# A gated recurrence, a spatial gating block and routed attention on one core: a new order for all engines, low parts on VectorE, early composites, swapped key halves

**Trace summary.** How to read it: one execution, slowest core, us unless ns; L and a number is a source line. 1 busy time by engine, 2 the same in 40 slices (tenths; PEclk the granted TensorE clock), 3 DMA queues, 4 the chain that set the end, 5 groups by cost and what they waited for, 6 DMA issues and landing times.

```text
span 680.8 us, 16183 instructions
## 1 busy us (share of the span) xinstructions
PE 603.7 (89%) x6834; PEld 499.7 (73%) x6834; DVE 311.8 (46%) x735; ACT 230.5 (34%) x508; POOL 283.8 (42%) x383
## 2 busy tenths in 40 slices
PE   0668998999888998999988998999978997999898
PEld 0554677888766777888866777988866777998665
DVE  8552545564436335564336325564326323323451
ACT  2213355111336335111326336211326433123462
POOL 7343674342327334442227424442226424223380
PEclk9999898999989998999979999999989998999999
DMA  7293330233010010333010010330000010000001
GB/s 233 56 278 107 107 98 18 68 83 80 1 59 1 21 40 2 83 83 81 0 59 1 21 39 4 82 81 2 1 1 0 21 39 0 1 1 1 0 2 59
DMA packets 39303, 32.63 MB, mean 48 GB/s; under 512 B 28800, under 2 KB 35584, under 8 KB 39104
## 3 DMA queue, kind: packets, MB, share of 16 engines
q1 hardware_dynamic: 39232, 31.60, 16.4%
HBM read 27.07 MB, written 4.52 MB: 46 GB/s over the span
## 4 chain that ended last, share of the span: by engine, by line
PE 73%; DVE 13%; ACT 6%; issue 3%; DMA 2%; POOL 1%; SPq 1%; ACTq 0%; DVEq 0%
PE tb L944 32%; PE sA L944 25%; PE ob L944 8%; PE sB L944 5%; DVE nmax L877 5%; PE tb L1116 4%; ACT late L717 2%; DMA OT<-in_wout_t 1%; DVE X L784 1%; DVE bst L837 1%; DVE pt L789 1%; ACT pt L662 1%; POOL VK L560 1%; ACT RU L717 1%; ACT outb L724 1%
## 5 line engine op out<-in xcount | busy, mean ns | idle before, releaser
L944 PE MATMUL tb<-w_hi,VK 128*128 128x384 f32 x240 | 71.9, 359 | 5.4 <-POOL VK L560 5.4
L611 POOL TENSOR_SCALAR rr<-rs 128x2 f32<-128x2 f32 x48 | 10.7, 224 | 129.6 <-DVE wins L824 65.4
L944 PEld LDWEIGHTS tb<-w_hi,VK 128*128 128x128 f32 x240 | 45.7, 195 | 7.0 <-issue 5.9
L877 DVE TENSOR_REDUCE nmax<-sA 128x1 f32<-128x640 f32 (+3 forms) x48 | 32.0, 708 | 39.3 <-PE sA L944 39.3
L587 POOL TENSOR_TENSOR rstd<-ve,mhalf 128x1 f32<-128x1 f32 x24 | 13.3, 555 | 85.5 <-DVE ve L846 85.5
L837 DVE BATCH_NORM_STATS2 bst<-pt 128x6 f32<-128x512 f32 x24 | 16.7, 694 | 65.6 <-ACT pt L662 65.6
L944 PE MATMUL sA<-w_hi,VK 128*128 128x384 f32 x144 | 42.9, 356 | 0.8 <-issue 0.8
L944 PE MATMUL tb<-w_lo,VK 128*128 128x384 f32 x120 | 41.6, 347 | 0.0
L602 POOL TENSOR_TENSOR GQ<-RU,GQ 128x384 fp32r<-128x384 f32 x16 | 16.5, 1029 | 46.7 <-ACT GQ L690 46.7
L613 POOL TENSOR_TENSOR rr<-rr,mone 128x2 f32<-128x2 f32 x48 | 34.1, 710 | 4.0
L944 PE MATMUL tb<-wo_sb,OT 128*128 128x320 f32 x96 | 31.9, 456 | 3.4 <-DVE OT L887 1.9
(11 more groups left out here) (215 smaller groups left out, 1638.7 us busy)
## 6 DMA issues: line engine op xcount, KB each, us to landing
qkT<-in_qkT SPq DMA_DIRECT2D x48, 160.0 KB
KVN<-in_kvN SPq DMA_DIRECT2D x24, 320.0 KB, 4.5
Y<-in_oN SPq DMA_DIRECT2D x4, 960.0 KB, 5.1
stage<-in_weights SPq DMA_DIRECT2D x10, 384.0 KB, 6.6
out<-outb SPq DMA_DIRECT2D x24, 160.0 KB, 1.8
late<-in_wcat SPq DMA_DIRECT2D x1, 1158.0 KB, 7.5
RL<-rows_scratch SPq DMA_DIRECT2D x48, 12.0 KB
OT<-in_wout_t SPq DMA_DIRECT2D x1, 768.0 KB, 9.7
```

Of the source, the lines that this page charges most:

```text
L877: V.tensor_reduce(nmax[:, n:n + 1], scores_of(x, e), AX.X, ALU.max, negate=True).then_inc(max_ready, 1)
L944: return nc.tensor.matmul(out, lhsT, rhs, start=start, stop=stop, **kw)
```

**Starting point.**

- time, median of 3: 687.9 us
- profiled execution's own time: 682.67 us
- its span: 680.8 us
- TensorE (PE) busy: 603.7 us, 89%
- weight loads (PEld) busy: 499.7 us, 73%
- VectorE (DVE) busy: 311.8 us, 46%
- ScalarE (ACT) busy: 230.5 us, 34%
- GpSimd (POOL) busy: 283.8 us, 42%
- chain that ended last: PE 73%, DVE 13%, ACT 6%

**Task.**

```python
# 1. recurrence over t, per batch and head (then sigmoid output gate)
m_new = max(f[t] + m, i[t])
C = exp(f[t] + m - m_new) * C + exp(i[t] - m_new) * outer(v[t], k[t])
n = exp(f[t] + m - m_new) * n + exp(i[t] - m_new) * k[t]
y[t] = sigmoid(o[t]) * (C @ q[t]) / max(abs(n @ q[t]), 1)
# 2. spatial gating, x is (4, 768, 320)
h = relu(x @ w_in); u, v = h[..., :512], h[..., 512:]
v_n = (v - mean(v)) / sqrt(var(v) + 1e-6)
x2 = (u * (w_spatial @ v_n + b_spatial)) @ w_out
# 3. four attention experts of width 64, causal, the two best per token mixed
logits = x2 @ w_gate                       # top 2 of 4, softmax over these
ye = softmax(causal(scale * (x2 @ wq[e]) @ (x2 @ wk[e]).T)) @ (x2 @ wv[e]) @ wo[e]
```

**Patch.**

`RAMP` and the functions that generated a batch's order are replaced by two word lists, which all engines follow (a word with + belongs to the next batch). The evictions have one word for both engines, and the scaling of keys has a word of its own, `kw`. The low parts of v, of the weights and of the composites move from GpSimd to VectorE; the composites' low parts read PSUM, and their raw copies go. The first two composites stand ahead of the lists, in banks of their own, and the loads of their operands, of the first output gate and of the weights are issued by ScalarE. For the second four heads the two 64-key halves of each chunk are swapped in DRAM, and so are the decay columns of the keys; the products change their quarter of the array accordingly. The weights times values then write two banks, are added to T in four parts, and wait for the carried state first.

```diff
-RAMP = """D0 w0 S0 D1 w1 O0 S1 D2 w2 O1 S2 D3 w3 O2 S3 c0 D4 O3 c1 xt0 xt1 xt2 w4 v0 S4 D5 w5 v1 w6 O4 u0 S5 c2 v2 w7 u1
-O5 u2 w8 c3 xt3 xt4 xt5 u3 w9"""
+RAMP = """w0 kw0 kw1 D0 S0 w1 O0 D1 S1 w2 kw2 O1 D2 kw3 S2 w3 D3 O2 S3 w4 D4 xt0 xt1 xt2 O3 kw4 u0 S4 w5 v0 D5 O4 u1 kw5 u2 S5
+w6 w7 u3 O5 v1 v2 xt3 xt4 xt5 w8 c2 w9 v3 v4 v5 u4 u5 vend c3"""
+BATCH = """v3 v4 u1 kw0+ v5 u2 D0+ u3 vend u4 u5 S0+ sp0.0 sp0.1 O0+ kw1+ sig+ kw2+ D1+ sp1.0 S1+ sp1.1 sp2.0 D2+ O1+ sp2.1
+gated0 sp3.0 S2+ sp3.1 gated1 gated2 sp4.0 gated3 u6 sp4.1 sp5.0 gated4 D3+ O2+ sp5.1 u7 sp6.0 kw3+ gated5 S3+ sp6.1
+gated6 kw4+ sp7.0 sp7.1 D4+ O3+ vc0 q0.0 kw5+ S4+ q0.1 D5+ O4+ k0.0 xt0+ S5+ k0.1 gated7 vc1 O5+ vc2 vc3 xt1+ vc4 xt2+
...
+turn11.0 v2+ out5 pv11 out1 ship5 u0+ ship1 out0 ship0 keep11"""
...
-        psPV = obank[:, 0:2 * HC].rearrange("p (h n) -> p h n", h=H)
+        psPV = [x.rearrange("p (h n) -> p h n", h=HH) for x in (obank[:, 0:HC], psI[:, 1, 2 * HC:3 * HC])]
...
             def apply(m, c, b):
...
-                for h in range(H):
-                    for u in range(2):
-                        mm(psPV[half(u), h, :], W[half(u), r, h * CS:h * CS + CS], vN[half(u), r, h, :])
                 pe.wait_ge(mst_ready, (NC + 1) * b + c + 2)
+                for h, u, g in tiles4():
+                    keys, n = half(u ^ g), HH * g + h
+                    mm(psPV[u ^ g][half(u), h, :], W[keys, r, n * CS:n * CS + CS], vN[keys, r, n, :])
...
+            pe.wait_ge(c_ld, 32)
+            compose(0)
             pe.wait_ge(consts, 11)
             pe.wait_ge(gstack, 2)
...
+            compose(1)
             pe.wait_ge(gdecay, 2 * NS)
...
+            act.wait_ge(gate_ld, 32)
+            act.wait_ge(consts, 11)
+            act.dma_start(wcat, A["wcat"].rearrange("p (k n) -> p k n", k=KT)).then_inc(c_ld, 16)
+            act.dma_start(wout_t, A["wout_t"].rearrange("p (k n) -> p k n", k=KT)).then_inc(c_ld, 16)
+            act.dma_start(Y[:, :, :], A["oN"][0, :, :].rearrange("(c p) n -> p c n", p=P)).then_inc(o_ld, 16)
+            for n in range(2):
+                piece(n)
+            composed_hi(0)
+            act.wait_ge(gtr, 1)
...
-                V.tensor_tensor(Tr, Tr, psPV, ALU.add).then_inc(o_read, 1)
+                for u in range(2):
+                    for g in range(2):
+                        part = Tr[CS * u:CS * u + CS, HH * g:HH * g + HH, :]
+                        V.tensor_tensor(part, part, psPV[u ^ g][CS * u:CS * u + CS], ALU.add).then_inc(o_read, 1)
...
+            def weight_lo(n):
+                c = piece_cols(n)
+                dve.wait_ge(w_hi, n + 1)
+                V.tensor_tensor(w_los[:, c], raw(n), w_his[:, c].bitcast(f32), ALU.subtract).then_inc(w_lo, 1)
+
+            def low_v(b, t):
+                dve.wait_ge(vn_hi, NC * b + t + 1)
+                V.tensor_tensor(vn[:, 1, t, :], rv[:, t % 4, :], vn[:, 0, t, :].bitcast(f32),
+                                   ALU.subtract).then_inc(vn_lo, 1)
...
+    def swapped(x):
+        x = tokens(x).reshape(B, NC, 2, CS, 2, HH, D)
+        return np.stack([x[:, :, :, :, 0], x[:, :, ::-1, :, 1]], 4).reshape(B, S, H, D)
```

More of the change, by code:

```diff
@@ L74, in turns @@
     return [[(e, 0, 4)] for e in range(2)] + [[(e, 4, n) for e in range(2)]]
[L77 to L95, removed]
@@ L98 @@
-PIECE = ("D", "S", "O")
[L99 to L130, removed]
@@ L133 @@
-RAMP = """D0 w0 S0 D1 w1 O0 S1 D2 w2 O1 S2 D3 w3 O2 S3 c0 D4 O3 c1 xt0 xt1 xt2 w4 v0 S4 D5 w5 v1 w6 O4 u0 S5 c2 v2 w7 u1
-O5 u2 w8 c3 xt3 xt4 xt5 u3 w9"""
-STEPS = [(word.rstrip("0123456789"), 0, int(word.lstrip("DSOwcxtvu"))) for word in RAMP.split()]
+PIECE = ("D", "S", "O")
+RAMP = """w0 kw0 kw1 D0 S0 w1 O0 D1 S1 w2 kw2 O1 D2 kw3 S2 w3 D3 O2 S3 w4 D4 xt0 xt1 xt2 O3 kw4 u0 S4 w5 v0 D5 O4 u1 kw5 u2 S5
+w6 w7 u3 O5 v1 v2 xt3 xt4 xt5 w8 c2 w9 v3 v4 v5 u4 u5 vend c3"""
+BATCH = """v3 v4 u1 kw0+ v5 u2 D0+ u3 vend u4 u5 S0+ sp0.0 sp0.1 O0+ kw1+ sig+ kw2+ D1+ sp1.0 S1+ sp1.1 sp2.0 D2+ O1+ sp2.1
@@ new lines @@
+gated0 sp3.0 S2+ sp3.1 gated1 gated2 sp4.0 gated3 u6 sp4.1 sp5.0 gated4 D3+ O2+ sp5.1 u7 sp6.0 kw3+ gated5 S3+ sp6.1
+gated6 kw4+ sp7.0 sp7.1 D4+ O3+ vc0 q0.0 kw5+ S4+ q0.1 D5+ O4+ k0.0 xt0+ S5+ k0.1 gated7 vc1 O5+ vc2 vc3 xt1+ vc4 xt2+
+score0 vc5 score1 q1.0 gates q1.1 xt3+ k1.0 xt4+ xt5+ score2 score3 evict0.0 turn0.0 k1.1 evict1.0 score4 turn1.0
+evict2.0 turn2.0 pv0 evict2.1 keep0 score5 turn2.1 evict3.0 turn3.0 evict3.1 pv1 keep1 evict4.0 turn3.1 score6
+evict3.2 turn4.0 evict5.0 pv2 turn3.2 evict4.1 turn4.1 keep2 score7 turn5.0 evict5.1 evict6.0 score8 turn5.1 pv3
@@ new lines, with step @@
+evict6.1 keep3 turn6.0 turn5.2 evict5.2 score9 turn6.1 evict7.0 turn7.0 evict7.1 pv4 keep4 score10 evict8.0 evict7.2
+turn7.1 turn7.2 pv5 turn8.0 turn8.1 pv6 turn9.0 keep5 pv7 evict9.0 evict10.0 keep6 evict8.1 keep7 score11 evict9.1
+turn9.1 pv8 turn10.0 turn9.2 keep8 evict9.2 v0+ out2 out4 ship2 pv9 ship4 keep9 v1+ out3 ship3 pv10 keep10 evict11.0
+turn11.0 v2+ out5 pv11 out1 ship5 u0+ ship1 out0 ship0 keep11"""
+def step(word, b):
+    own, ahead = word.rstrip("+"), word.endswith("+")
+    name = own.rstrip("0123456789.")
+    return (name, b + ahead, *(int(n) for n in own[len(name):].split(".") if n))
@@ L136 @@
+STEPS = [step(word, 0) for word in RAMP.split()]
 for b in range(B):
-    STEPS += moe(b, set(STEPS)) + attention(b)
+    begun = set(STEPS)
+    batch = [step(word, b) for word in BATCH.split()]
+    STEPS += [at for at in batch if at not in begun and at[1] < B]
 RINGS, TURNS = (5, 6, 2), (5, 6)
@@ L143 @@
 _when = {5: -3, 6: -2, 2: -1}
+for n, k in enumerate((3, 4, 7, 2)):
+    use = ("c", 0, n // 2, n % 2)
+    BANK[use], BEFORE[use], AT[use] = k, None, len(AT)
+    if k in _used:
+        _used[k], _when[k] = use, len(BANK)
 def _take(use, among):
@@ L165 @@
         _take(use, RINGS)
-        AT[use] = len(AT)
+        if name != "sp":
+            AT[use] = len(AT)
+    if name == "sp" and at[1]:
+        AT["sp", b, at[0]] = len(AT)
     if name == "q":
@@ L181 @@
         _take(("score", b, at[0]), (2,))
+COLS_SET = 6
 KST, KAY = 3 * (NC - 1) + 1, 2
@@ L254, in build @@
         wcat = low[:, 0:KT * CW].rearrange("p (k n) -> p k n", k=KT)
-        craw = late[:, 2 * NC * DU - 2 * CW:2 * NC * DU].rearrange("p (r n) -> p r n", r=2)
         ge, gt = (AR[:, j * NC * E * E:(j + 1) * NC * E * E].rearrange("p (t i j) -> p t i j", t=NC, i=E) for j in range(2))
@@ L298, in build @@
         bank = {0: sA[:, 0:512], 1: sA[:, 512:1024], 2: sA[:, 1024:1536], 3: sB[:, 0:512], 4: sB[:, 512:1024],
-                5: tbank[0][:, :], 6: tbank[1][:, :]}
+                5: tbank[0][:, :], 6: tbank[1][:, :], 7: obank[:, :]}
         psG, psE = tbank[0], tbank[1]
@@ L316, in build @@
         w_hi, w_lo = sem("w_hi"), sem("w_lo")
-        c_hi, c_raw, c_lo, biased = sem("c_hi"), sem("c_raw"), sem("c_lo"), sem("biased")
+        c_hi, c_lo, biased = sem("c_hi"), sem("c_lo"), sem("biased")
         ring_full, x_hi, x_ready = sem("ring_full"), sem("x_hi"), sem("x_ready")
@@ L327, in build @@
         t_in = sem("t_in")
+        exp_table = sem("exp_table")
         lx_ready, lexp_ready, lchain = sem("lx_ready"), sem("lexp_ready"), sem("lchain")
@@ L341, in c_cols, with c_psum @@
             return slice(0, 2 * EV) if j == 0 else slice(2 * EV, CW)
+        def c_psum(m, j):
+            c = c_cols(j)
+            return ring_bank("c", 0, m, j)[:, 0:c.stop - c.start]
         def c_dst(hl, m, j):
@@ L367, in released @@
             if name == "c":
-                return c_raw, 2 * at[0] + at[1] + 1
+                return c_lo, 2 * at[0] + at[1] + 1
             if name == "v":
@@ L437, in ogate @@
             def ogate(b):
-                if b:
-                    sp.wait_ge(ring_full, ring_at("xt", b - 1, 2 * KT - 1))
+                sp.wait_ge(ring_full, ring_at("xt", b - 1, 2 * KT - 1))
                 sp.dma_start(Y[:, :, :], A["oN"][b, :, :].rearrange("(c p) n -> p c n", p=P)).then_inc(o_ld, 16)
[L442 to L445, removed]
             sp.dma_start(t1[0:BH, :], A["f_gate"]).then_inc(gate_ld, 16)
@@ L449, in _ @@
             chunk(0)
[L450 to L453, removed]
             sp.wait_ge(ones_set, 1)
@@ L462, in _ @@
             decays(0)
+            chunk(1)
             decays(1)
-            n = NST
             for c in range(2, NC + 2):
                 chunk(c)
[L467 to L478, removed]
+            sp.dma_start(bias[:, :], A["b_sp"].partition_broadcast(P)).then_inc(bias_ld, 16)
+            sp.dma_start(wo_sb[:, :, :], A["wo"].rearrange("(k p) n -> p k n", p=P)).then_inc(wo_ld, 16)
             ogate(1)
@@ L535, in _ @@
                                Ae[:, :, CS - 1:CS].to_broadcast([BH, NS, CS]), ALU.add).then_inc(gstack, 1)
[L537 to L547, removed]
             def scale_k(m, c, b):
@@ L554, in scale_k @@
                 pool.tensor_tensor(kN[:, r, :, :], kN[:, r, :, :], wcol, ALU.mult).then_inc(kw_ready, 1)
[L556 to L561, removed]
```

(94 more changed lines are left out.)

**Predicted.** TensorE, busy for 89% of the span, was taken as the bound, so the change was costed by work and holes taken off its line: 687.9 - 9.5 - 9 - 3 = about 666 us, range 654 to 679.

**Outcome.** Run time went down by 10.9%.

The changed kernel takes 609.71 us (median of 4 runs, 608.64 to 610.44), against 687.4 us for the kernel before on the same chip: ratio 0.8909, 95% interval 0.8869 to 0.8948 (the two medians divided give 0.887). The forecast was 666 us, with a range of 654 to 679 us. The direction was right; the gain of 78 us is over three times the 21 us that were forecast.

A forecast was written before the change was run, and what follows sets the result against it.

The forecast's parts named there:

- the new order spreads the rest: TensorE's waits for low parts of v: VectorE makes them in less than 5.4 us, the new order spreads what remains.
- the 4 us for the low parts: Low parts of v leave GpSimd for VectorE: 4 us gained, less 1 us for the fourfold add in each chunk's settling.
- the 16.6 us at the start: Front of the ramp: TensorE waits 16.6 us for the gates, and both first composites move into that wait.
- 3 us behind a load: Front of the ramp: some 3 us of idle time behind the 9.68 us load, counted as gain beside the composites.
- 5.4 us behind low parts: TensorE waited 5.4 us in three places for low parts of v; VectorE should do them in less.
- the stretches with chunks for full: Stretches holding the chunks have no idle TensorE time, so nearly all of the 9 to 10 us lies on the path.
- Faster weights times values: Products in 24 chunks: swapped key halves use four quarters, about 0.4 us each, so 9 to 10 us.
- Composites in the front: Front of the ramp: both first composites move into TensorE's wait for the gates, net gain 9 us.
- 11.4 and 3 less 4: Front of the ramp: up to 11.4 us of composite work, some 3 us idle behind the load, 4 us taken back.
- the 4 us it took back: Ramp: early loads compete with short row transfers for the first chunk, and weight products also wait for the carried state.
- Low parts off GpSimd: Low parts of v move to VectorE, removing TensorE waits of 5.4 us: 4 us counted, less 1 us for adds.
- The feared loss on VectorE: VectorE late for attention's maxima and evictions: 2 us holes in some 15 places per batch, about 697 us; slower 0.06.

**Why the prediction was right in its way and wrong in its size.**

**The main cause, which the prediction priced at next to nothing: the order of the words in the steady cycle.** The prediction gave "the new order spreads the rest" a part of 4 us. With the new batch list alone, and every engine's work as before, the kernel took 623.97 us against 685.61 for the kernel before on the same chip, which is about 60 of the 78 us gained. With the old order put back alone into the changed kernel, in the ramp too, it took 677.93 us. All engines walk through one list, so a word placed too early makes TensorE stand until another engine has finished. TensorE's timeline of the kernel before shows how this looks, in the attention half (start us, us, what, count, idle time before it and what ended it):

```profile
346.91 0.90 PE L1039 MATMUL sA<-ident,Y 128*128 128x128 f32 x3 [2.57 <-ACT late L717]
...
361.38 1.04 PE L1116 MATMUL tb<-ident,late 128*128 128x128 f32 x8
363.40 0.41 PE L1116 MATMUL tb<-ident,late 128*128 128x128 f32 x2 [0.98 <-DVE pt L882]
```

The transposes of the next batch's x want a PSUM bank that an exponential still reads, and stand 2.57 us. The third block of turns follows the first eight at once, and stands 0.98 us for an eviction. In the timeline of after, other matmuls stand between the turns, and none of these lines has idle time before it:

```profile
319.41 0.60 PE L1109 MATMUL tb<-ident,late 128*128 128x128 f32 x4
319.94 0.66 PE L935 MATMUL ob<-pt,late 128*64 128x128 f32 x8
320.53 0.66 PE L1109 MATMUL tb<-ident,late 128*128 128x128 f32 x4
321.11 0.92 PE L935 MATMUL sB<-late 64*128 64x384 f32 x4
```

The step that failed was the choice of what to add up: the new order stood in the sum only as a part of the 4 us for the low parts. The page gave 77.1 us of idle TensorE time; the prediction priced the 16.6 us at the start, 3 us behind a load and 5.4 us behind low parts, and took the stretches with chunks for full. That last was nearly right (1.8 of the 10.7 idle us of the middle cycle lie there), but the attention half was not looked at, and holes made by the common list were weighed only as a risk of the change. The other 52 us (77.1 - 16.6 - 3 - 5.4), in short waits of which none is above 3.9 us, were not priced, though a new list for all engines acts on each of them. The run with the new batch list brought TensorE's idle time in the middle cycle from 10.67 to 0.14 us.

**Idle time was not the whole price of a hole.** With that list the same 1696 matmuls of the middle cycle were also busy 6.6 us less (143.67 to 137.09). A part is the clock. In the kernel before, TensorE's granted clock around the transposes above, by stretches (columns as before):

```profile
331.52:346.50 14.98, 10.67 (x65) 9.45 (x63) 6.57 (x21) 3.63 (x10) 6.12 (x12) 1.00 0.00 1
346.50:353.30 6.80, 6.39 (x21) 5.95 (x22) 1.66 (x3) 2.69 (x7) 2.67 (x4) 0.50 0.46 145
353.30:368.30 15.00, 14.02 (x113) 9.27 (x113) 8.43 (x16) 6.62 (x17) 6.78 (x11) 1.00 0.01 1
```

TensorE was busy for 10.67 of 15 us, at the end with transposes and then the 2.57 us of waiting, in which the granted clock fell. It then stood at 0.50, that is at 1.2 instead of 2.4 GHz, for 6.8 us. The rows of the same query products at either level, from the timeline of the kernel before:

```profile
350.14 0.84 PE L944 MATMUL tb<-GS,w_hi 128*128 128x384 f32 x2
...
351.10 0.84 PE L944 MATMUL tb<-GS,w_hi 128*128 128x384 f32 x2
...
353.67 0.51 PE L944 MATMUL sA<-GS,w_hi 128*128 128x384 f32 x2
...
354.20 0.51 PE L944 MATMUL sA<-GS,w_hi 128*128 128x384 f32 x2
```

Three matmuls (the two shown and the one with the low part between the rows) take 0.96 us from start to start at the lower level and 0.53 us at the higher, so 6.8 us at the lower cost some 3 us (an estimate). In the cycles of the kernel with the new batch list the granted clock is 1.00 throughout. The Trainium skill, page "TensorE: Matmul & The Clock Gate", section "HAM oscillation — how this bites in real kernels", describes a kernel whose waits between bursts of matmuls sent the array back to its lower rate. Those waits were longer than any in this stretch; this trace shows such a fall, 6.8 us at 0.50, from a wait of 2.57 us behind transposes, and no run tells what share the transposes have in it. The remaining 3.5 us of busy time were not taken apart.

**Faster weights times values: right.** The prediction gave 0.4 us for each of 24 chunks, because the state products of the same shape run in all four quarters of the array, and weights times values used two. Counted to the start of the next products, 32 of them take 0.46 us in the trace after and 0.92 us in the kernel before. Of two kernels with the new batch list, one with the old halves of the keys and one with the swapped ones, the first needs 2.2 and 2.8 us more in the two cycles that hold six chunks (137.23 against 135.04 and 134.47). That is 0.36 to 0.46 us per chunk. Issuing the products for four heads and then for the other four, so that neighbours share two quarters, cost 0.26 us per chunk; in that run's trace the first eight products start in pairs 0.06 us apart, the pace of the kernel before, then four in each 0.06 us. The Trainium skill, page "TensorEngine Tiling (Array Packing)", section "Gotcha 1: PSUM Pressure", says that different row tiles cannot use the same PSUM bank at the same time. No price of this shows here: the pairs keep the same pace whether their two row halves write one bank, as in the kernel before, or two.

**Composites in the front: about half of what was counted.** The prediction moved the first two composites into the wait at the start, for a net 9 us; its own terms, 11.4 and 3 less 4, come to 10.4. With the old front and the new batch list the first gates come at 177.85 us, in the changed kernel, with the same batch list, at 168.55 us, 9.3 us earlier. But that stretch also holds twelve chunks with faster products, 4.8 us at 0.4 us each, so some 4.5 us are left for the front and the new ramp list together (an estimate). With the old order put back, the early composites stay and only the ramp list is the old one; there the first gates come at 172.08 us against 176.84 in the kernel before, and these 4.8 us are no more than the chunks give. So the early composites show no gain without the new ramp list, and no run has them alone. Their price is that the first chunk's products start at 31.1 us instead of 23.8, and the wait for the carried state, which the prediction had among the 4 us it took back, is there with 4.7 us in the ramp.

The clock in the ramp of the changed kernel (columns as before):

```profile
33.00:63.70 30.70, 22.69 (x617) 20.43 (x613) 23.24 (x63) 7.97 (x13) 8.04 (x11) 0.50 0.53 140
```

TensorE spends 30.7 us of the ramp at 1.2 GHz, and the mean of the first stretch is 0.90, against 0.98 in the kernel before. This difference is not the price of the front: the kernel before shows a granted clock of 1.00 in its ramp, yet its 32 state products took 1.04 us there (at 25.99 us), as long as in the changed kernel at 0.50 (at 40.16 us), and 0.63 us in the later cycles of both. What the ramp would take at the full rate was not tried.

**Low parts off GpSimd: wrong.** The prediction counted up to 4 us, from 5.4 us of waits. With them put back on GpSimd alone the kernel took 608.34 us, no more than the 609.71 us of the change. (The low parts of the weights and composites were not put back.) The waits went with the order, not with the engine: the new list on the old engines has 0.14 us of idle TensorE time in its middle cycle.

**The feared loss on VectorE did not come.** Its busy time rose from 72 to 79 us in a cycle of 134 us, and no wait of TensorE for it is left there. The 697 us that the prediction named for this case do not follow from its holes: 15 of 2 us are 30 us in one batch, and 120 us in four.

**What to carry to other kernels.**

Where one engine sets the pace and all engines follow one list, take its whole idle time from the page first, and ask of every short wait whether the change moves the word that waits; 13 waits of 0.2 to 2.6 us in each cycle were worth more here than every named cost of the change. Count what comes behind a hole too: the same matmuls were busy 6.6 us longer per cycle when 10.7 us of holes lay between them. To see what an order is worth, put it alone into the old kernel and take it alone out of the new one; here the two runs gave about 60 and 68 of 78 us, the second with the ramp's order in it.

**What was not expected of the hardware.**

- After a stretch with 10.67 of 14.98 us busy, and no wait above 2.57 us, TensorE stood at half its clock for the next 6.8 us; just before the fall it had only transposes and that wait. The granted clock fell in or just behind that wait in each cycle of the kernel before (means of 0.97 to 0.98), and in none of the cycles after (1.00).
- Weights times values in two quarters at a time started in pairs 0.06 us apart, whether the pair wrote one PSUM bank or two.
- In the ramp of the kernel before the granted clock reads 1.00, but its state products took 1.04 us, as long as those of the changed kernel at 0.50.
